# An expert stage in tiles of 256 rows alone, and in tiles of 256 and of 128 rows

## The edit

The tiles from the sixth on are 15 pairs of one tile of 256 rows and one of 128, instead of 26 tiles of 256. In a tile of 128 rows the rows are stationary and the first matrix moves past them, 18 matmuls of 512 columns; the result comes out row by row, is turned by eight transposes on TensorE, and is split after that. The weights are loaded in halves, the splits of the next tile's second matrix start while the second product of the tile before still runs, and its loads are issued up to two tiles ahead. The table that names each tile's expert and rows has 35 entries of two sizes (more operations on VectorE in the first tiles). The wide layer's weights are loaded first thing in a step, in the tiles from the sixth on, one sixteenth a pair after the first pair.

```diff
 T = 256
-NT = (2 * N + E * (T - 1)) // T
-REG = N + T
+TS = T // 2
+NPAIR = (2 * N // TS - E) // 2
+NSING = (2 * N + E * (TS - 1)) // TS - 2 * NPAIR
+NT = NPAIR + NSING
+REG = N + TS
 PAD_ROW = E * REG
-ROWS = PAD_ROW + T
+ROWS = PAD_ROW + TS
...
+def whole(k):
+    return Tile(False, k, k, 2 * k)
+def two_parts(i):
+    return Tile(False, NA + 2 * i, NA + i, 2 * NA + 3 * i)
+def one_part(i):
+    return Tile(True, NA + 2 * i + 1, NPAIR + i, 2 * NA + 3 * i + 2)
...
-            def load_w1(i):
-                e = sp.value_load(tile_tab[0:1, 0, bass.ds(i, 1)], min_val=0, max_val=E - 1)
-                sp.dma_start(w1_raw[:], w1[bass.ds(e, 1)].rearrange("o (c p) f -> p (o c) f", p=P)).then_inc(w1_raw_in, 16)
-            def load_w2(i):
-                e = sp.value_load(tile_tab[0:1, 0, bass.ds(i, 1)], min_val=0, max_val=E - 1)
-                sp.dma_start(w2_raw[:], w2[bass.ds(e, 1)].rearrange("o (g p) d -> p (o g) d", p=P)).then_inc(w2_raw_in, 16)
...
+            def load_w1(t, hf):
+                e = sp.value_load(tile_tab[0:1, 0, one(t.at)], min_val=0, max_val=E - 1)
+                cols = slice(hf * F // 2, (hf + 1) * F // 2)
+                sp.dma_start(w1_raw[:, :, cols], w1[bass.ds(e, 1), :, cols].rearrange("o (c p) f -> p (o c) f", p=P)).then_inc(w1_raw_in[hf], 16)
+            def load_w2(t, hf):
+                e = sp.value_load(tile_tab[0:1, 0, one(t.at)], min_val=0, max_val=E - 1)
+                sp.dma_start(w2_raw[:, hf * FC // 2:(hf + 1) * FC // 2, :],
+                             w2[bass.ds(e, 1), hf * F // 2:(hf + 1) * F // 2, :].rearrange("o (g p) d -> p (o g) d", p=P)).then_inc(w2_raw_in[hf], 16)
...
+            def stage(st):
+                after(sp, stage_lo, 2 * st)
+                sp.dma_start(stage_in[:], w_in[:, bass.ds(st * P, P)].rearrange("(c p) f -> p c f", p=P)).then_inc(stage_in_s, 16)
+                sp.dma_start(stage_out[:], w_out[bass.ds(st * P, P), :]).then_inc(stage_out_s, 16)
+            def tile_loads(t, second, third, st):
                 if st is not None:
-                    after(sp, stage_lo, 2 * st)
-                    sp.dma_start(stage_in[:], w_in[:, bass.ds(st * P, P)].rearrange("(c p) f -> p c f", p=P)).then_inc(stage_in_s, 16)
-                    sp.dma_start(stage_out[:], w_out[bass.ds(st * P, P), :]).then_inc(stage_out_s, 16)
-                reg_wait(sp, w2_lo_s, 2 * i + 2)
-                load_w2(i + 1)
+                    stage(st)
+                if second is not None:
+                    reg_wait(sp, w2_lo_s, 2 * t.n + 2)
+                    load_w2(second, 1)
+                if third is not None:
+                    reg_wait(sp, xT_full, t.n + 2)
+                    load_x(third)
+                    for hf in range(2):
+                        reg_wait(sp, w1_lo_s, 2 * t.n + 3 + hf)
+                        load_w1(third, hf)
...
-            for i in range(NA - 1):
-                tile_loads(i, None)
+            load_x(whole(0))
+            for hf in range(2):
+                sp.wait_ge(w1_lo_s, 1 + hf)
+                load_w1(whole(1), hf)
+            sp.wait_ge(xT_full, 1)
+            load_x(whole(1))
+            sp.wait_ge(w2_lo_s, 1)
+            load_w2(whole(1), 0)
+            tile_loads(whole(0), whole(1), whole(2), None)
+            tile_loads(whole(1), whole(2), whole(3), None)
+            tile_loads(whole(2), whole(3), whole(4), None)
             clear_pads()
-            tile_loads(NA - 1, None)
-            with sp.Fori(NA, S0) as i:
-                tile_loads(i, None)
+            sp.wait_ge(table_ready, 4)
+            sp.wait_ge(padded, 16 * (E + 1))
+            sp.wait_ge(scattered[1], 16 * JB * 2 * 2)
+            tile_loads(whole(3), whole(4), two_parts(0), None)
+            sp.wait_ge(table_ready, 6)
+            tile_loads(whole(4), two_parts(0), one_part(0), None)
             sp.wait_ge(mapped, 1)
-            tile_loads(S0, 0)
-            with sp.Fori(1, NST) as st:
-                tile_loads(st + S0, st)
-            with sp.Fori(S0 + NST, NT) as i:
-                tile_loads(i, None)
+            tile_loads(two_parts(0), one_part(0), two_parts(1), 0)
+            tile_loads(one_part(0), two_parts(1), one_part(1), 1)
+            with sp.Fori(1, NSING - 1) as i:
+                tile_loads(two_parts(i), one_part(i), two_parts(i + 1), i + 1)
+                tile_loads(one_part(i), two_parts(i + 1), one_part(i + 1), None)
+            tile_loads(two_parts(NSING - 1), one_part(NSING - 1), None, NST - 1)
...
+            def up_rows(t, s):
+                pe.wait_ge(xT_hi_s, t.xs + 1)
+                pe.wait_ge(xT_lo_s, t.xs + 1)
+                pe.wait_ge(h_lo_s, (FC // 2) * t.n)
+                for hf in range(2):
+                    pe.wait_ge(w1_hi_s, 2 * t.n + 1 + hf)
+                    pe.wait_ge(w1_lo_s, 2 * t.n + 1 + hf)
+                    cols = slice(hf * F // 2, (hf + 1) * F // 2)
+                    for c in range(KD):
+                        o = ps[:, 2 + hf, :]
+                        pe.matmul(o, xT_hi[:, c, 0:TS], w1_hi[:, c, cols], start=(c == 0), stop=False)
+                        pe.matmul(o, xT_lo[:, c, 0:TS], w1_hi[:, c, cols], start=False, stop=False)
+                        mm = pe.matmul(o, xT_hi[:, c, 0:TS], w1_lo[:, c, cols], start=False, stop=(c == KD - 1))
+                    mm.then_inc(h_full, FC // 4)
+            def turn_h(s, hf):
+                pe.wait_ge(h_rows, 2 * s + 1 + hf)
+                for j in range(FC // 2):
+                    mm = pe.transpose(ps[:, 4 + hf, j * TS:(j + 1) * TS], h_row[:, hf, j * P:(j + 1) * P], ident[:])
+                mm.then_inc(h_turned, 1)
+            def down(t):
+                pe.wait_ge(y_copied, t.n)
+                parts = 1 if t.one else 2
                 for f in range(FC):
+                    if f % (FC // 2) == 0:
+                        pe.wait_ge(w2_hi_s, 2 * t.n + 1 + 2 * f // FC)
+                        pe.wait_ge(w2_lo_s, 2 * t.n + 1 + 2 * f // FC)
                     if f % 2 == 0:
-                        pe.wait_ge(h_hi_s, (FC // 2) * i + f // 2 + 1)
-                        pe.wait_ge(h_lo_s, (FC // 2) * i + f // 2 + 1)
-                    for a in range(2):
+                        pe.wait_ge(h_hi_s, (FC // 2) * t.n + f // 2 + 1)
+                        pe.wait_ge(h_lo_s, (FC // 2) * t.n + f // 2 + 1)
+                    for a in range(parts):
                         o = ps[:, 6 + a, 0:DM]
                         cols = slice(a * P, (a + 1) * P)
                         pe.matmul(o, h_hi[:, f, cols], w2_hi[:, f, :], start=(f == 0), stop=False, skip_group_check=True)
                         pe.matmul(o, h_hi[:, f, cols], w2_lo[:, f, :], start=False, stop=False, skip_group_check=True)
                         mm = pe.matmul(o, h_lo[:, f, cols], w2_hi[:, f, :], start=False, stop=(f == FC - 1), skip_group_check=True)
+                    if f == FC // 2 - 1:
+                        mm.then_inc(y_half, 1)
                 mm.then_inc(y_full, 1)
...
-            with pe.Fori(NA, NT) as i:
-                tile_pe(i)
+            turn_tile(whole(0))
+            for k_ in range(NA):
+                up(whole(k_), lambda b, k_=k_: first_step(k_, b))
+                turn_tile(whole(k_ + 1) if k_ + 1 < NA else two_parts(0))
+                first_step(k_, FC // 2)
+                down(whole(k_))
+            with pe.Fori(0, NSING - 1) as i:
+                up(two_parts(i))
+                turn_tile(one_part(i))
+                down(two_parts(i))
+                up_rows(one_part(i), i)
+                turn_h(i, 0)
+                turn_tile(two_parts(i + 1), after_one=i)
+                turn_h(i, 1)
+                down(one_part(i))
...
+            def w1_high(t, hf):
+                reg_wait(act, w1_raw_in[hf], 16 * t.n + 16)
+                follow(act, h_full, (FC // 2) * t.n - (2 if hf == 0 else 0))
+                cols = slice(hf * F // 2, (hf + 1) * F // 2)
+                cp(w1_hi[:, :, cols], w1_raw[:, :, cols], w1_hi_s)
+            def w2_high(t, hf):
+                reg_wait(act, w2_raw_in[hf], 16 * t.n + 16)
+                after(act, (y_half, y_full)[hf], t.n)
+                rows = slice(hf * FC // 2, (hf + 1) * FC // 2)
+                cp(w2_hi[:, rows, :], w2_raw[:, rows, :], w2_hi_s)
...
+            def rows_high(t, s):
+                for hf in range(2):
+                    reg_wait(act, h_full, (FC // 2) * t.n + (hf + 1) * FC // 4)
+                    nc.scalar.activation(h_row[:, hf, :], ps[:, 2 + hf, :], ACT.Relu).then_inc(h_rows, 1)
+                for hf in range(2):
+                    reg_wait(act, h_turned, 2 * s + 1 + hf)
+                    nc.scalar.activation(h_hi[:, hf * FC // 2:(hf + 1) * FC // 2, 0:TS], ps[:, 4 + hf, :].rearrange("p (c t) -> p c t", t=TS),
+                                         ACT.Copy).then_inc(h_hi_s, FC // 4)
+            def tile_act(t, nxt, st, step=lambda k_: None):
+                after(act, y_full, t.n)
```

(203 more changed lines are left out.)

157 lines of the change are left out of this document (67 added, 90 removed).

## The computation

```python
for e in range(E):                      # E = 8, x is 3072 x 384
    for k in range(2):
        mask = top2[:, k] == e
        h = np.maximum(x[mask] @ w1[e], 0.0)
        out[mask] += top2_w[mask, k, None] * (h @ w2[e])
...
h = x @ w_in
g = h - np.tanh(h)
return (g @ w_out).astype(np.float32)
```

## Where the time went without the edit

| | before |
|---|---|
| time, median of 3 runs | 1263.3 us |
| profiled execution: its time / its span | 1248.69 / 1247.0 us |
| busy share of the span: PE, DVE, ACT | 94%, 58%, 43% |
| PE busy in 368.6 to 500, 500 to 600, 600 to 700 us | 131.4, 100.0, 100.0 us |
| DVE busy in 280 to 330 us | 41.5 us |
| DMA share in the three windows of 368.6 to 700 us | 0.70, 0.74, 0.69 |
| relu with which ScalarE takes a bank of the first product (128x512) | 0.59 us |
| mean granted clock of PE, whole span | 0.945 |

### One profiled run, no edit

How to read it: one execution, slowest core, us unless ns; L and a number is a source line. 1 busy time by engine, 2 the same in 40 slices (tenths; PEclk the granted TensorE clock), 3 DMA queues, 4 the chain that set the end, 5 groups by cost and what they waited for, 6 DMA issues and landing times. The chain is left out here.

```text
span 1247.0 us, 25009 instructions
## 1 busy us (share of the span) xinstructions
PE 1174.9 (94%) x9553; PEld 1142.7 (92%) x9553; DVE 717.1 (58%) x1047; ACT 537.4 (43%) x782; POOL 112.5 (9%) x140
## 2 busy tenths in 40 slices
PE   6898978897999999999999999949999999999998
PEld 5787867797999999999999999949999999999998
DVE  7979888748765756576666655523333333343433
ACT  5444533355355555556555555412322322223322
POOL 1000224213100000000000000030101101101010
PEclk8879778699999999999999999969999999999999
DMA  8445445365867777777676656520101101011010
GB/s 166 98 102 106 108 113 171 132 239 196 312 239 245 235 243 249 256 229 255 233 272 218 226 202 241 180 85 1 57 5 53 57 0 57 16 41 57 0 57 19
DMA packets 176523, 179.87 MB, mean 144 GB/s; under 512 B 96816, under 2 KB 159280, under 8 KB 176464
## 3 DMA queue, kind: packets, MB, share of 16 engines
q1 hardware_dynamic: 159152, 146.25, 37.5%
q0 software_dynamic: 6528, 20.06, 4.7%
q10 hardware_dynamic: 10784, 12.78, 2.8%
HBM read 149.18 MB, written 29.88 MB: 144 GB/s over the span
## 5 line engine op out<-in xcount | busy, mean ns | idle before, releaser
L1390 DVE TENSOR_TENSOR w_lo<-w_raw,w_hi 128x1536 fp32r<-128x1536 f32 x126 | 215.9, 1755 | 174.6 <-ACT w_hi L804 174.5
L686 PE MATMUL ps<-xT_hi,w_hi 128*128 128x256 f32 x744 | 213.6, 287 | 8.6 <-DVE xT_lo L1390 4.5
L687 PE MATMUL ps<-xT_lo,w_hi 128*128 128x256 f32 x744 | 212.6, 286 | 0.0
L688 PE MATMUL ps<-xT_hi,w_lo 128*128 128x256 f32 x744 | 212.5, 286 | 0.0
L1390 DVE TENSOR_TENSOR gg<-ps,th 128x768 f32<-128x768 f32 x64 | 61.3, 957 | 234.1 <-ACT th L1003 234.1
L804 ACT ACTIVATE w_hi<-w_raw 128x1536 fp32r<-128x1536 f32 x126 | 180.1, 1478 | 31.9 <-issue 25.0
L704 PE MATMUL ps<-w_hi,h_hi 128*128 128x384 f32 x496 | 168.9, 341 | 1.4 <-DVE h_lo L1468 1.4
L706 PE MATMUL ps<-w_hi,h_lo 128*128 128x384 f32 x496 | 166.2, 335 | 0.0
L705 PE MATMUL ps<-w_lo,h_hi 128*128 128x384 f32 x496 | 165.9, 334 | 0.0
L1003 ACT ACTIVATE th<-ps 128x768 f32<-128x768 f32 x64 | 52.0, 813 | 240.0 <-PE ps L755 240.0
L686 PEld LDWEIGHTS ps<-xT_hi,w_hi 128*128 128x128 f32 x744 | 144.7, 195 | 10.1 <-issue 7.8
(11 more groups left out here) (213 smaller groups left out, 1907.8 us busy)
## 6 DMA issues: line engine op xcount, KB each, us to landing
w_raw<-in_moe_w SPq DMA_DIRECT2D x64, 1536.0 KB, 6.6
xt_in<-xg SPq DMA_DIRECT2D x32, 384.0 KB, 5.1
yg<-y_out ACTq DMA_DIRECT2D x31, 384.0 KB, 4.8
k_pad<-in_k SPq DMA_DIRECT2D x32, 144.0 KB, 3.3
v_nat<-in_v SPq DMA_DIRECT2D x32, 144.0 KB, 3.3
out<-o_out SPq DMA_DIRECT2D x8, 576.0 KB, 4.0
w_nat<-in_w SPq DMA_DIRECT2D x15, 288.0 KB, 3.0
r_pad<-in_r SPq DMA_DIRECT2D x30, 144.0 KB, 2.8
```

The lines of the kernel that those rows point to most:

```text
L686: pe.matmul(o, w1_hi[:, c, cols], xT_hi[:, c, :], start=first, stop=False, skip_group_check=True)
L687: pe.matmul(o, w1_hi[:, c, cols], xT_lo[:, c, :], start=False, stop=False, skip_group_check=True)
L688: mm = pe.matmul(o, w1_lo[:, c, cols], xT_hi[:, c, :], start=False, stop=(c == KD - 1), skip_group_check=True)
L1390: vec.tensor_tensor(dst, a, b, ALU.subtract).then_inc(s, 1)
```

## Measured

Run time went down by 2.7%.

| | before | after |
|---|---|---|
| time, median of 4 runs each | 1261.97 us (1260.21 to 1264.66) | 1228.88 us (1226.65 to 1229.12) |
| ratio | | 0.9732, 95% interval 0.9709 to 0.9755 |
| profiled execution: time / span | 1248.69 / 1247.0 us | 1226.65 / 1225.1 us |
| busy PE, DVE, ACT | 94%, 58%, 43% | 92%, 61%, 46% |
| last eviction of the fifth tile, of the stage | 348.86, 808.3 us | 350.13, 778.2 us |

The kernel is 33.1 us faster. The two traces differ by only 21.9 us, and that has to be explained too.

What follows compares the result with a forecast made beforehand. TensorE was taken to bound the expert stage: 15 pairs of 28.4 us, 426 us instead of 459.4, save 33 us; table work gives 3 us back. So 1263.3 - 30 = 1233 us, range 1220 to 1254.

Steps and rivals of the forecast that it cites:

- That TensorE alone sets the stage's time: Expert stage: TensorE bounds it, with no idle time from 368.6 to 700 us; 26 tiles take 17.67 us each.
- A pair of 28.4 us, 33 us less in the stage: Tiles from the sixth on: 27.4 us of TensorE work plus waits a pair, 426 us for 15 pairs instead of 459.4.
- the wait before the second product: Small tile: TensorE waits 0.65 us while the turned result passes ScalarE, TensorE, ScalarE and VectorE.
- The reason given for the wait before the large tile: Before the next tile: 0.4 us of waiting, since its splits, 1.48 and 1.76 us each half, have less time to hide.
- 3 us lost to the longer table work in the first tiles: First tiles: longer table work on VectorE, busy 83% of 280 to 330 us, gives 3 us back.
- The sum: Whole kernel: 1263.3 us less 30 us gives 1233 us.
- the base: Time of the kernel before from which the forecast subtracts its gain: 1263.3 us.
- A DMA share of about 0.8, and no wait for weights: Transfers grow from 31 to 35 sets of weights, DMA share from 0.70 to 0.74 to about 0.8; they should still fit.
- The way to a slower kernel: Small tile bound by its weights, loads and splits, lasting 17.67 us: 71 us more, 1334 us; slower was given 0.07.

## Afterwards

### Why the prediction was right

**The main cause.** The change made the kernel 33.1 us faster (ratio 0.9732, 0.9709 to 0.9755) because the last 26 tiles of the expert stage, 460.8 us in a second trace of the kernel before, became 15 pairs that take 428.1 us. TensorE has no idle time there before (from 370 us on), so its time is the stage's time. Both parts of the change are needed: 896 rows of padding fewer, and a small tile whose matmuls are wide. With the small tiles kept but their first matrix stationary, 128 rows moving, the kernel took 1261.07 us, no better than before on the same chip (1258.67 us; ratio 1.0013, 0.9975 to 1.0052): the small tile's 72 narrow matmuls start 0.11 us apart, 8.1 us in all, nearly as long as the 72 of a tile of twice the rows (0.12 us apart), and that small tile takes 13.30 us, far more than half of a large one's 17.6. With the matrix moving, 18 matmuls of 512 columns take 4.1 us, the turning about 0.9 us and a wait of 0.59 us more, and the small tile takes 10.96 us. Wide matmuls in tiles of 256 rows were not tried. By the paces of the traces (an estimate) they would gain nothing: 36 matmuls of 512 columns are 8.2 us instead of 8.6, and 16 transposes cost 1.8 us.

**It is the width, not the operand's role.** With rows stationary and the result turned but the matrix moving in pieces of 128 columns, the kernel took 1287.49 us (a pair 32.34 us), more than the 1264.28 us of the kernel before on that chip; in pieces of 256 columns 1233.65 us (28.68 us); in pieces of 512, as changed, a pair takes 28.47 us. The kernels with pieces of 128 and of 256 columns ran once each; the pairs of their traces, and a distance of 54 us between the two, carry the argument. The pace of matmuls in the traces is 0.11 us at 128 columns, 0.12 at 256, 0.17 at 384, 0.23 at 512: nearly flat from 128 to 256, and about 0.055 us more for each 128 columns above. Every matmul loads a stationary operand of its own (8956 loads for 8956 matmuls on the page of the profile after).

The Trainium skill, page "TensorE: Matmul & The Clock Gate", section "LDWEIGHTS (loading the stationary operand)", puts such a load at P/1.2 ns, 107 ns for 128 columns; the 0.11 us floor of the traces agrees with it. That the load sets this floor was not tested by a run of its own (one with fewer loads for the same matmuls). The same page's section "Back-to-back issue gap" gives about 81 and 131 ns for streams of 128 and 512 columns; in these float32r matmuls the traces show about 112 and 229 ns, and the measurement decides.

**The new order of loads and splits.** With all tiles of 256 rows but loads, splits and table as in the change, the kernel took 1260.35 us beside 1258.67 us (ratio 0.9997, 0.9961 to 1.0032), 17.62 us a tile. So the order of loads and splits is no source of the gain. That the small tile needs it, so as not to wait for weights, is likely but was not tried.

**The steps of the prediction.**
- That TensorE alone sets the stage's time, and that a stage without idle time gets shorter only by work taken from TensorE: right; with large tiles alone, the same loads and splits changed nothing, and the changes of the small tile's matmuls moved the time roughly by what they put on TensorE: 15 times 2.3 us with the matrix stationary (32 us measured), 15 times 3.9 us with pieces of 128 columns (61 us between the traced executions).
- A pair of 28.4 us, 33 us less in the stage: 28.47 us, and 31.4 us less than in the first trace of before, 32.7 us less than in the second. The terms: 18 matmuls of 512 columns 4.1 us instead of the 4.3 that were scaled from those of 256 columns; the wait before the second product 0.59 us instead of 0.65; before the next large tile 0.24 us instead of 0.4; the large tile 17.51 us, with this 0.24 in it, where 17.33 were put down without. The reason given for the wait before the large tile, splits of weights that have less time to hide, is not shown: the profile names no releaser, and with large tiles only, in the same order of splits, TensorE had no such wait. What causes it stays open.
- 3 us lost to the longer table work in the first tiles: this term was too large. The fifth eviction comes at 350.13 us, against 348.86 and 350.02 us in the two traces of before. VectorE was busy 83% of 280 to 330 us before, 92% after; a high busy share was taken for a cost. The work is not quite free: from 285 to 352 us TensorE waits 7.7 us for VectorE's split of the next rows (xT_lo), which queues behind table work there, and 4.5 us before; but with its other waits it stands 8.6 us after and 8.1 us before.
- The sum: 1233 us lies 4.1 us above the measured 1228.88. Of these, 3 us are that term, and 1.3 us the base (1263.3 us were known, 1261.97 is the median with one more run); the stage itself gave 0.7 us less than the 33.4 us of the sum, by the second trace of before.
- A DMA share of about 0.8, and no wait for weights: 0.85 between 380 and 500 us, at 277 GB/s, and no wait. (The kernel before loads 32 sets of weights, one more than it has tiles, and not 31; after, 35.)
- The way to a slower kernel, a small tile bound by its weights to 17.67 us: it did not happen, the small tile takes 10.96 us.

**What the comparison of the first two traces hides.** The traces of the kernel before and after differ by 21.9 us only. The profiled execution of before (1248.69 us) was over 11 us shorter than each of its timed ones, by the wide layer, which the change doesn't touch: from its first to its last eviction, seven groups, it took 360.0 us there, 368.2 in the second trace of before and 369.0 after. Against the second trace, taken from an execution of 1259.43 us, the change saves 32.6 us. A profiled execution's own time should be held against the timed ones before traces are subtracted.

### What to carry to other kernels

Before tiles are made smaller to save padding, look at the pace of matmuls by width: here one of 128 columns costs nearly what one of 256 costs, and small tiles gained nothing until the other operand, 512 columns wide, was the one that moves, even with eight transposes and a wait to pay for it. In a stretch where the bound engine has no idle time, a better order of loads gives nothing; add up that engine's instructions for the new tile, and the waits of the new chain from the durations of its passes.

### What the runs showed of the hardware that was not expected

The wide layer, code that no kernel here changes, ran at two paces. ScalarE's timeline of its tanh (th) at the start of the second group, in the first trace of before:

```profile
886.01 0.81 ACT L1003 ACTIVATE th<-ps 128x768 f32<-128x768 f32 x1 [1.86 <-PE ps L755]
889.13 0.81 ACT L1003 ACTIVATE th<-ps 128x768 f32<-128x768 f32 x1 [2.31 <-PE ps L755]
...
892.25 0.81 ACT L1003 ACTIVATE th<-ps 128x768 f32<-128x768 f32 x1 [1.58 <-PE ps L755]
```

and in the second:

```profile
888.54 0.81 ACT L1003 ACTIVATE th<-ps 128x768 f32<-128x768 f32 x1 [1.86 <-PE ps L755]
892.95 0.81 ACT L1003 ACTIVATE th<-ps 128x768 f32<-128x768 f32 x1 [3.59 <-PE ps L755]
...
894.78 0.81 ACT L1003 ACTIVATE th<-ps 128x768 f32<-128x768 f32 x1 [0.29 <-PE ps L755]
```

There the second tanh starts 4.41 us after the first instead of 3.12, though TensorE's matmuls follow each other there without a gap, as in the first trace, so that its product was ready in time. So the low part of the split product (g_lo) comes late, and TensorE waits up to 1.0 us for it in each of the 8 groups (7.1 us in all, none in the first trace). A group takes 51.3 us in the first trace, and 52.4 to 52.7 us in the second, after the change and in the traces of the four changed kernels of the experiments, so of seven traces the first alone has the faster pace. The row names TensorE's matmul as what released ScalarE, but the last matmul of its product was over about 1.4 us earlier; what holds ScalarE there stays open, and was not tried.
